# Later rounds' Gram products moved into the first triangular solve, with the loads and stores around them

### Which function is being tuned?

```python
k_n = k / (np.linalg.norm(k, axis=-1, keepdims=True) + 1e-06)
for t in range(S):
    kt, vt, bt = (k_n[:, :, t], v[:, :, t], beta[:, :, t, None])
    y[:, :, t] = np.einsum('bhd,bhde->bhe', q[:, :, t], state)
    v_old = np.einsum('bhde,bhd->bhe', state, kt)
    state = state + bt[:, :, :, None] * np.einsum('bhd,bhe->bhde', kt, vt - v_old)
...
x = (silu(x @ w_gate) * (x @ w_val)) @ w_out
h = x @ w_in
out = np.where(h > 0.0, h, np.exp(np.minimum(h, 0.0)) - 1.0) @ w_out2
```

### What was edited?

The keys of rounds 1 to 5 are loaded by themselves at the start, into room that belongs to buffers of the gated layer not yet in use (`k_two` to `k_five`). The Gram products of rounds 2 to 5 leave the steps (`LOOK` goes, and with it `take_products`) and follow those of round 1 while round 0 is eliminated; the results go to `left2` ... `right4` and from there to DRAM (`spill_ahead`), and the part that couples the blocks is fetched back later (`fetch_low`). Round 0's system is no longer sent through DRAM: ScalarE and VectorE copy the diagonal blocks and VectorE transposes them. Round 2's cross products leave steps 15 and 16 and stand behind `update(1, 1)`, ahead of the first layer; ScalarE copies them out and VectorE masks them at steps 8 and 9. Before the first step VectorE does two of fourteen parts of round 1's elimination, not five, and the others at two a step. Loads and some small pieces of work have another order. In the first group of matmuls of the gated layer, those that need the lo part of x come last.

```diff
-LOOK = {2: 3, 3: 12, 4: 24, 5: 35}
-CROSS = {2: 15, 3: 27, 4: 37, 5: 45}
-BEFORE, EARLY = 5, 14
+CROSS = {3: 27, 4: 37, 5: 45}
+MASK = 8
+AHEAD = (2, 3, 4, 5)
+FILL = 2
+BEFORE, EARLY = 2, 14
...
+            load_keys(1)
+            load_keys(2)
+            load_keys(3)
+            load_keys(4)
+            load_keys(5)
+            spill_blocks(1)
+            spill_ahead(2)
             for k in range(2):
                 load_kv(0, k)
+            spill_ahead(3)
+            place_inverses(0)
+            fetch_blocks(1)
+            load_queries(1)
+            sp.wait_ge(t_g, grams_until(5))
             load_w(0)
-            spill_blocks(1)
             load_w(1)
-            fetch_blocks(1)
-            place_inverses(0)
+            load_queries(FILL)
             load_w(2)
...
             for g in range(FIRST):
-                mask_cross(0, g)
+                dve.wait_ge(t_g, g + 1)
+                for k in range(2):
+                    o = slice(ODD + LB * k, ODD + LB * k + LB)
+                    last = ops.tensor_copy(Gr[o, FP * g:FP * g + FP, :], by_pair(gram_bank[g], FP)[o, :, LB * k:LB * k + LB])
+                last.then_inc(diag_high, 1)
+            dve.wait_ge(diag_low, FIRST)
+            dve.wait_ge(diag_high, FIRST)
+            ops.transpose(Lsys, Gr.rearrange("p t c -> p c t")).then_inc(systems, 1)
+            dve.wait_ge(systems, 1)
             coefficients(0)
             some(0, 0, 1)
             turn(0)
             turn_norms(0)
             scale_values(0)
-            split_w(0)
-            split_w(1)
+            for g in range(FIRST):
+                mask_cross(0, g)
+            dve.wait_ge(zeros, 3)
+            add_state(0)
             coefficients(1)
             turn_norms(1)
+            rest_of(1)
             mask_cross(1, 0)
-            dve.wait_ge(zeros, 3)
-            add_state(0)
             mask_cross(1, 1)
-            rest_of(1)
+            split_w(0)
             mask_cross(1, 2)
+            mask_cross(1, 3)
+            split_w(1)
             some(1, 0, EARLY)
             some(1, 1, EARLY)
-            mask_cross(1, 3)
             add_state(1)
-            some(1, 2, EARLY)
             for k in range(KT):
                 split_first_x(k)
-            some(1, 3, EARLY)
-            some(1, 4, EARLY)
             for t in range(NR * FG):
...
+                if MASK <= t < MASK + 2:
+                    mask_fill(t - MASK)
...
+            def take_ahead(r, g):
+                act.wait_ge(t_g, FIRST * r + g + 1)
+                if r == 5:
+                    act.wait_ge(d_go, 16 * NB)
+                p, t = by_pair(gram_bank[g], FP), slice(FP * g, FP * g + FP)
+                copy(ahead[r][0][:, t, :], p[:, :, 0:LB])
+                copy(ahead[r][1][:, t, :], p[:, :, LB:CK]).then_inc(e_g, 1)
...
             root(0)
             for g in range(FIRST):
                 take_gram(1, g)
-            split_w(0)
-            split_w(1)
+            for r in AHEAD:
+                for g in range(FIRST):
+                    take_ahead(r, g)
             act.wait_ge(turned, 1)
...
             root(1)
             take_u(0)
             take_outputs(0)
+            split_w(0)
             take_u(1)
+            split_w(1)
             take_outputs(1)
...
             for g in range(FIRST):
                 cross(0, g)
-            pe.wait_ge(e_a, FIRST)
+            for r in range(1, 2 + len(AHEAD)):
+                for g in range(FIRST):
+                    gram(r, g)
+            pe.wait_ge(e_g, grams_until(AHEAD[-1]))
             pe.wait_ge(d_bet, 16)
-            warm(12)
-            warm_until(0, 10)
-            for g in range(FIRST):
-                gram(1, g)
-            warm_until(10, STEPS)
+            for u in range(27, STEPS):
+                pe.wait_ge(inv, 2 * u + 1)
+                warm(1)
+            pe.wait_ge(inv, 2 * STEPS)
+            warm(5)
             couple(0)
             corners(0)
-            cross(1, 0)
             solve(0, 0)
             solve(0, 1)
-            cross(1, 1)
             update(0, 0)
             update(0, 1)
             outputs(0, 0)
             outputs(0, 1)
+            cross(1, 0)
             project(1, 0)
             project(1, 1)
-            cross(1, 2)
+            cross(1, 1)
             solve(1, 0)
             solve(1, 1)
+            cross(1, 2)
             cross(1, 3)
             outputs(1, 0)
             outputs(1, 1)
             update(1, 0)
             update(1, 1)
+            for g in range(FIRST):
+                cross(FILL, g)
             for t in range(NR * FG):
...
-                for r in LOOK:
-                    if LOOK[r] <= t < LOOK[r] + GROUPS:
-                        products(r, t - LOOK[r], 0)
+                for r in CROSS:
                     if CROSS[r] <= t < CROSS[r] + GROUPS:
-                        products(r, t - CROSS[r], 1)
+                        products(r, t - CROSS[r])
```

More of the change, by code:

```diff
@@ L54, in program @@
     x1 = dram("x1", [DM, TOK])
-    scrG = dram("blocks_G", [2, NB, LB, PC, LB])
+    scrG = dram("blocks_G", [NB, LB, PC, LB])
+    ahead_left = dram("ahead_left", [len(AHEAD), CH, PC, LB])
+    ahead_right = dram("ahead_right", [len(AHEAD), CH, PC, LB])
     STEPS = LB - 1
@@ L123, in program @@
             h_raw = early("h_raw", [CH, 2, N])
+        with ExitStack() as raw:
+            k_five = early("k_five", [CH, PC, CK])
+            k_four = early("k_four", [CH, PC, CK])
+            ga_skip = early("ga_skip", [CH, DEEP * WG * CH - 2 * PC * CK])
+            left2 = early("left2", [CH, PC, LB])
+            right2 = early("right2", [CH, PC, LB])
+            left3 = early("left3", [CH, PC, LB])
+            right3 = early("right3", [CH, PC, LB])
+        with ExitStack() as raw:
+            gc_skip = early("gc_skip", [CH, DEEP * WG * CH + 2 * PC * LB])
+            queries = early("queries", [CH, PC, CK])
         w_lo = sb("w_lo", [CH, DEEP, WG, CH], F32R)
@@ L126, in program @@
         h_lo = sb("h_lo", [CH, 2, N], F32R)
+        with ExitStack() as raw:
+            k_three = early("k_three", [CH, PC, CK])
+            k_skip = early("k_skip", [CH, 2 * WG * CH - PC * CK])
+            k_two = early("k_two", [CH, PC, CK])
+        with ExitStack() as raw:
+            gb_skip = early("gb_skip", [CH, DEEP * WG * CH + 2 * N + KT * N])
+            left4 = early("left4", [CH, PC, LB])
+            right4 = early("right4", [CH, PC, LB])
+            left5 = early("left5", [CH, PC, LB])
+        keys = {2: k_two, 3: k_three, 4: k_four, 5: k_five}
+        ahead = {2: (left2, right2), 3: (left3, right3), 4: (left4, right4), 5: (left5, Gr)}
         w_hi = sb("w_hi", [CH, DEEP, WG, CH], F32R)
+        h_hi = sb("h_hi", [CH, 2, N], F32R)
         x_hi = sb("x_hi", [CH, 2, KT, N], F32R)
-        h_hi = sb("h_hi", [CH, 2, N], F32R)
         y = sb("y", [CH, KT, N])
@@ L150, in by_pair, with grams_until, crosses_until @@
             return bank.rearrange("p (h c) -> p h c", h=n)
-        def groups_until(r):
-            return FIRST * min(r + 1, 2) + GROUPS * max(r - 1, 0)
+        def grams_until(r):
+            return FIRST * (r + 1)
+        def crosses_until(r):
+            return FIRST * min(r + 1, FILL + 1) + GROUPS * max(r - FILL, 0)
         def chunks_until(c, s=1):
@@ L217, in spill_block @@
             o = slice(LB * i, LB * i + LB)
-            eng.dma_start(scrG[r % 2, i], Gr[o] if i % 2 else Gl[o, r % 2]).then_inc(d_go, 16)
+            eng.dma_start(scrG[i], Gr[o] if i % 2 else Gl[o, r % 2]).then_inc(d_go, 16)
         def fetch_block(eng, r, i):
             o = slice(LB * i, LB * i + LB)
-            eng.dma_start(Lsys[o], scrG[r % 2, i].rearrange("s n t -> n s t")).then_inc(d_gi, 16)
+            if r in AHEAD:
+                src = (ahead_right if i % 2 else ahead_left)[r - 2, o]
+            else:
+                src = scrG[i]
+            eng.dma_start(Lsys[o], src.rearrange("s n t -> n s t")).then_inc(d_gi, 16)
         def place_inverse(eng, r, i):
@@ L262, in load_kv, with load_keys, load_queries @@
                              kv[r * CH:r * CH + CH, t.start * RW:t.stop * RW]).then_inc(d_kv, 16)
+            def load_keys(r):
+                a, b = (MA[0:D, 1, 0], MB[ODD:PR, 1, 0]) if r == 1 else (keys[r][0:D], keys[r][ODD:PR])
+                n = PC * CK
+                sp.dma_start(a.rearrange("p t c -> p (t c)"), kqa[r * CK:r * CK + D, 0:n]).then_inc(d_k[r], 16)
+                sp.dma_start(b.rearrange("p t c -> p (t c)"), kqb[r * D:r * D + D, 0:n]).then_inc(d_k[r], 16)
+            def load_queries(r):
+                n = PC * CK
+                if r == 1:
+                    a, b, rows = MA[0:CK, 1, 1], MB[ODD:PR, 1, 1], CK
+                else:
+                    sp.wait_ge(d_ahead[3 - 2], 48)
+                    a, b, rows = queries[0:D], queries[ODD:PR], D
+                sp.dma_start(a.rearrange("p t c -> p (t c)"), kqa[r * CK:r * CK + rows, n:2 * n]).then_inc(d_qa[r], 16)
```

(165 more changed lines are left out.)

13 lines of the change are left out of this document (7 added, 6 removed).

### Where does the old version spend its time?

How to read it: one execution, slowest core, us unless ns; L and a number is a source line. 1 busy time by engine, 2 the same in 40 slices (tenths; PEclk the granted TensorE clock), 3 DMA queues, 4 the chain that set the end, 5 groups by cost and what they waited for, 6 DMA issues and landing times.

```text
span 1060.4 us, 22099 instructions
## 1 busy us (share of the span) xinstructions
PE 1039.5 (98%) x9804; PEld 862.8 (81%) x9804; DVE 645.3 (61%) x1037; ACT 414.0 (39%) x611; POOL 12.8 (1%) x17
## 2 busy tenths in 40 slices
PE   7889999999999999999999999999999999999998
PEld 6678888888888888887788888788888888888887
DVE  4978636885595589579544565554544545445444
ACT  1243443444343443443444554433333333333332
POOL 3000000000000000000000000000000000000000
PEclk9889999999999999999999999999999999999999
DMA  7717427441844275243334663100101010010000
GB/s 160 204 47 193 121 67 220 147 103 52 241 125 109 76 213 144 67 158 90 96 99 134 193 202 104 60 0 22 39 1 60 1 43 18 1 60 1 30 0 30
DMA packets 79567, 98.91 MB, mean 93 GB/s; under 512 B 53712, under 2 KB 53840, under 8 KB 79472
## 3 DMA queue, kind: packets, MB, share of 16 engines
q1 hardware_dynamic: 73056, 93.31, 31.2%
q10 hardware_dynamic: 6416, 4.20, 1.6%
HBM read 77.04 MB, written 12.58 MB: 85 GB/s over the span
## 4 chain that ended last, share of the span: by engine, by line
PE 91%; DVE 6%; DMA 1%; issue 1%; ACT 1%; SPq 0%; ACTq 0%; DVEq 0%
PE pU L827 36%; PE pD L827 23%; PE pC L827 20%; PE pF L827 12%; DVE area L445 2%; DVE area L449 2%; DVE w_lo L493 1%; DVE area L418 0%; DVE h_raw L512 0%; DMA area<-blocks_G 0%; ACT y L620 0%; DVE h_lo L516 0%; DMA blocks_G<-area 0%; DMA area<-kqb 0%; DMA x_raw<-area 0%
## 5 line engine op out<-in xcount | busy, mean ns | idle before, releaser
L522 DVE TENSOR_SCALAR eh_raw<-pU 128x512 f32<-128x512 f32 x96 | 66.4, 691 | 177.2 <-PE pU L827 177.1
L827 PEld LDWEIGHTS pC<-area 48*64 48x64 f32 (+4 forms) x5504 | 146.0, 128 | 31.2 <-issue 24.8
L827 PE MATMUL pC<-area 32*32 32x32 f32 (+5 forms) x5504 | 155.6, 214 | 7.2 <-DMA area<-kqb 3.6
L704 ACT ACTIVATE eh_raw<-eh_raw 128x512 f32<-128x512 f32 x96 | 60.7, 632 | 189.6 <-DVE eh_raw L522 189.6
L620 ACT ACTIVATE w_hi<-w_raw 128x1152 fp32r<-128x1152 f32 x72 | 83.9, 1165 | 92.4 <-DMA w_raw<-w 92.4
L827 PE MATMUL pU<-x_hi,w_hi 128*128 128x512 f32 x288 | 115.7, 402 | 4.2 <-DVE x_lo L502 4.2
L827 PE MATMUL pU<-x_lo,w_hi 128*128 128x512 f32 x288 | 112.8, 392 | 0.0
L827 PE MATMUL pU<-x_hi,w_lo 128*128 128x512 f32 x288 | 112.7, 391 | 0.0
L827 PE MATMUL pU<-x_hi,e_hi 128*128 128x512 f32 x288 | 112.0, 389 | 0.0
L827 PE MATMUL pU<-x_lo,e_hi 128*128 128x512 f32 x288 | 112.0, 389 | 0.0
L827 PE MATMUL pU<-x_hi,e_lo 128*128 128x512 f32 x288 | 112.0, 389 | 0.0
(11 more groups left out here) (91 smaller groups left out, 1690.0 us busy)
## 6 DMA issues: line engine op xcount, KB each, us to landing
w_raw<-w SPq DMA_DIRECT2D x72, 576.0 KB, 3.9
area<-kv SPq DMA_DIRECT2D x12, 768.0 KB, 11.4
e_raw<-w SPq DMA_DIRECT2D x16, 384.0 KB, 4.5
area<-kqa SPq DMA_DIRECT2D x10, 512.0 KB, 7.0
x<-y SPq DMA_DIRECT2D x6, 768.0 KB, 6.1
x_raw<-x SPq DMA_DIRECT2D x6, 768.0 KB, 5.8
area<-kqb SPq DMA_DIRECT2D x10, 384.0 KB, 8.8
blocks_G<-area SPq DMA_DIRECT2D x22, 128.0 KB, 3.8
```

What stands on the lines that cost most here:

```text
L522: ops.tensor_scalar_min(eh_raw[:, t % 3], pU[:, t % 2], 0.0).then_inc(low_done, 1)
L704: nc.scalar.activation(h, h, ACT.Exp).then_inc(exp_done, 1)
L827: return nc.tensor.matmul(out, lhsT, rhs, start=start, stop=stop)
```

### How fast was the old version?

| what | us |
|---|---|
| median of 3 runs (1060.66 to 1065.28) | 1061.61 |
| the profiled execution: its own time / its span | 1062.19 / 1060.4 |
| TensorE busy | 1039.5 (98% of the span) |
| VectorE busy | 645.3 (61%) |
| ScalarE busy | 414.0 (39%) |
| TensorE's granted clock, mean of the span | 0.99 |

### Faster or slower?

New time over old: 1.0047, so close to no change.

The changed kernel takes 1067.74 us, median of 20 runs (1062.68 to 1072.64), beside 1061.86 us (1058.80 to 1066.18, 20 runs) of the kernel before. The ratio is 1.0047, 95% interval 1.0031 to 1.0063: slower by about half a per cent. The profiled execution took 1067.33 us with a span of 1065.6 us.

The account below looks back on a forecast made before the run. The prediction took TensorE, never resting in the gated layer's 72 steps, as the bound. Its terms: 1061.6 - 22.4 - 4.6 + 5 = 1039.6 us; it predicted 1039.5 us, 1031 to 1050 us eight times in ten.

Parts of the forecast that it names:

- the round trip: At the start, the path from Gram copies through DRAM and back, 6.6 us, gives way to one transpose: 4.6 us less.
- late transfers: First 50 us: loads share the queue and ScalarE's square root for round 1 stands ahead of chain copies; 2 us lost.
- Their new place costs little: During round 0's elimination TensorE only keeps itself busy; sixteen further half-size groups, about 16 us, were to go there.
- the strongest way to the other side: Last keys land after the elimination, weights queue behind: opening slides 20 us, steps lose another 10, end 1065 us; slower: 0.03.
- Removal of ten groups from the steps: Gated layer's steps: eight groups of Gram products and two of cross products leave, 2.24 us each, 22.4 us less.
- a busy VectorE: First steps: more of round 1's elimination falls into shorter steps, so down projections wait some 3 us.

### Why was the prediction wrong?

The forecast was 1039.5 us, and the kernel took 1067.74, beside 1061.86 before. By the traces the opening grew by 20.9 us, where 2.6 us less were forecast (4.6 off for the round trip, 2 given back for late transfers), and the steps and all behind them shrank by 15.7 us.

The main cause is the stream of Gram matmuls that was put on TensorE under the first elimination, which took nearly twice as long as it was priced: 35.4 us for 20 groups, at a price of 1.0 us each. With seven eighths of the Gram matmuls of rounds 2 to 5 left out there, and every load, copy and store kept, the kernel took 1051.98 us: a ratio to the kernel before of 0.9915 where the changed one has 1.0047, so about 14 us (0.0132 of 1061.86). The step that failed is "Their new place costs little": 16 more groups of 16 products, put at about 16 us, were to fit beside VectorE's elimination, with nothing put down for pauses or for a lower clock. In the trace the 20 groups of rounds 1 to 5 ran from 19.0 to 54.4 us and ended 14.7 us after the elimination had (39.67). At the pace that they reached late, 1.87 us for two groups, they need 18.7 us, and would have fitted into the 20.7 us from 19.0 us to the elimination's end. 9.4 us more are pauses without a visible releaser, after 126 or 127 pairs of weight load and matmul or a multiple of that, and the remaining 7.3 us go with the lower clock around them (64 matmuls took 3.41 us at a granted clock of 0.50). That the pauses are waits for instructions is inferred: each ended 1.4 to 1.6 us after a 16 KB packet of the instruction queue landed. How the three parts share the 14 us was not separated, since the run that cut the matmuls cut all three.

The prediction priced the products by the steady steps, where 64 small matmuls take 2.01 us and nine of 128x512, 2.27 us long, come behind them. In the opening 640 small ones follow one another. That such a stream uses up its instructions faster than they arrive fits the pauses, and is not shown by a run of its own.

The matmuls do not explain the whole miss: with seven eighths of them left out the kernel still took 12 us more than forecast. In its trace the couplings started 1.0 us earlier than in the kernel before and the first step 6.5 us later, and pauses of 1.29, 3.01 and 2.55 us stood between. With the transfers moved and the warming matmuls out besides (1051.60 us), ScalarE's square root for round 1 waited 3.89 us for the fetch of round 1's system, with copies of the chain behind it. The prediction had named that place, and had allowed 2 us for all late transfers. What each of these is worth no run isolated.

Part of the opening's loss followed from the delay. The warming matmuls, which ran beside the elimination before, stood behind the last Gram copy and took 5.9 us at the lower clock; left out, together with moving two transfers that alone made no difference, they gave back 6.6 us. Once the Gram matmuls were cut, the same edits gave nothing clear. The largest piece of the chain, a transfer of the inverses that took 17.66 us, was no cause: issued from another queue it left the time as it was (1.0048 against 1.0047). From the couplings to the first solve 3.3 us were lost, with a pause of 4.42 us among them. From the first solve to the first step another 3.2 us were lost, where the trace of the changed kernel has the last of round 2's cross products wait for VectorE's update of the state; no run isolated it:

```profile
96.82 1.15 PE L955 MATMUL pC<-queries,k_two 48*64 48x64 f32 x32 [2.45 <-DVE area L581]
```

The loads had been named as the strongest way to the other side, with an opening that slides by 20 us and an end at 1065 us. Size and end came close, the opening slid by 20.9 us, but that is a coincidence, since its condition did not come true: the last keys had landed by 34.3 us, ahead of the elimination's end, and were first used at 46.3. With a quarter of the key bytes of rounds 2 to 5 the median fell by 3.0 us, at a ratio of 1.0014 (0.9987 to 1.0041) whose interval overlaps the changed kernel's. With the transfers moved and the warming matmuls out, the same cut was worth 6.6 us (0.9985 to 0.9923), beside 8.4 us (to 0.9906) for the cut of the matmuls, and there the intervals do not tell which is worth more. So the loads have a part. The traces agree: with the DMA engines busy 46% of the time TensorE ran 505 matmuls without a pause, at 72% it ran 378, and at 99% it paused twice in a row after 126 or 127. But with the smaller loads a pause of 1.58 us also came while the DMA engines stood still, its packet having landed 0.2 us after it began. What decides when the next packet is asked for stays open. The Trainium skill, "DMA: Bandwidth & Descriptors", section "Queues, rings and completion order", says that each DMA engine goes round its queues and finishes a packet of one before it turns to the next; the rows here show the instruction packet among 146 of the loads, and do not show the order.

The other terms. The round trip through DRAM was put at 4.6 us, and the first transpose came 4.9 us earlier: right. Removal of ten groups from the steps was put at 22.4 us, with some 3 us given back to a busy VectorE and 2 us to late transfers. From the first step to the end 15.7 us were gained, so 6.7 us were lost on the way and not 3. By the first state update of each round's block, the gain was 3.0 us up to round 1 (two groups, 4.5 forecast), 7.9 up to round 2 (four, 9.0), 2.0 up to round 3 (two, 4.5), 1.6 up to round 4 (two, 4.5) and 1.3 up to round 5 (none). In the last two stretches of 4.5 the chain leaves TensorE, as with round 4's inverses, which SyncE issued behind other transfers. The chain of the changed kernel:

```profile
422.50 2.18 DVE area L553
424.72 2.24 PE pC L955 x128
...
431.08 4.50 SPq L270
...
435.62 3.58 DMA area<-area
...
439.34 2.07 PE pC L955 x64
```

In the kernel before, that stretch was TensorE from end to end. That shorter steps uncovered what longer ones had hidden is argued from these chains, and no run isolated it.

### What carries over to other kernels?

Idle time of TensorE beside a long chain on another engine is not free room for any matmuls. Many small products in a row cost more here, 1.77 us a group with the pauses, than the same products spread among large ones, 1.0 to 1.1 us; price them by a dense stretch of a trace, and let nothing that the chain needs stand behind them in program order. When one piece dominates the chain of waits, ask what would have ended last without it: here it hid a path that ended about 1 us earlier.

### What did the hardware show that was not expected?

TensorE stood still up to 5.21 us at a time in the middle of a group of products (5.23 us with two transfers moved to SyncE), with no semaphore to wait for, at distances of 126 or 127 pairs of weight load and matmul or a multiple; each of the changed kernel's five pauses in the opening ended 1.4 to 1.6 us after a 16 KB packet of the instruction queue had landed. The pauses belong to places in the program and not to moments: counted from the first matmul they stood behind the 223rd, 350th, 476th, 854th and 1108th, and with a quarter of the key bytes, at other times, behind the 223rd, 728th, 854th, 1108th and 1234th. In the kernel before, the opening shows one such pause, of 0.66 us, after 233 matmuls. And one transfer of 128 KB, issued on ScalarE's queue while SyncE's was full of loads, took 17.66 us to land where the two like it took 3.7 us in the kernel before.
